# Full-height tail tiles, attention in every second slot, and a value product at the head of a stage

### Which function is being tuned?

```python
# 1: attention, 4 heads of 32, r = 8
phi = lambda x: outer(S1 @ x, S2 @ x).reshape(64)      # per token and head
kv, z = einsum('bhsf,bhsd->bhfd', phi(k), v), sum_s(phi(k))
x = (phi(q) @ kv) / (phi(q) @ z + 1e-6)                # [4, 1088, 128]
# 2: channel mix
xk = mu_k * x + (1 - mu_k) * x_prev                    # x_prev: the token before
xr = mu_r * x + (1 - mu_r) * x_prev
y  = sigmoid(xr @ w_r) * (relu(xk @ w_k) ** 2 @ w_v)   # w_k: 128 x 1024
# 3: token mix
h = relu(y @ w_in); u, v = h[..., :512], h[..., 512:]
v_n = (v - mean(v)) / sqrt(var(v) + 1e-6)
out = (u * (w_spatial @ v_n + b_spatial)) @ w_out      # w_spatial: 1088 x 1088
```

### What was edited?

The tails of keys, values and queries are treated as whole tiles of 128 rows: the values are padded with zeros in memory and loaded by one transfer, the last 64 columns of the key tile are cleared once, and each map and each feature product is one instruction. In stages with a token mix the steps of attention move from slots 0, 1, 3, 4 of a group to 0, 2, 4, 6 (`mix` stays in slot 7). Slot 12 has six of the token mix's sums where it had eight, and slots 19 and 20 have eight where they had seven. The first value product of a stage stands ahead of the first `up`, on TensorE, on ScalarE and in the order of the banks.

```diff
-USUAL = Attention(0, 1, 3, 4, 7)
+USUAL = Attention(0,2,4,6,7)
...
-STEPS.update({slot: n for slot, n in zip(SLOTS[HEAD_END + 1:], (8, 7, 7, 7, 7, 7, 7, 7, 7, 8))})
+STEPS.update({slot: n for slot, n in zip(SLOTS[HEAD_END + 1:], (6, 7, 7, 7, 7, 7, 7, 8, 8, 8))})
...
         for g, j in SLOTS:
+            o += [("v", 0)] if spatial and (g, j) == SLOTS[0] else []
             o.append(("up", g, j))
...
-            if spatial and (g, j) in V_SLOT:
+            if spatial and V_SLOT.get((g, j)):
...
-    kraw = put("kraw", [P, S], F32)
+    kraw = put("kraw", [P, NT * P], F32)
...
-            sp.dma_start(vraw[:, 0:FULL, :], vx[b, 0:FULL * P, :].rearrange("(t p) c -> p t c", p=P)) \
-              .then_inc(sm["v_in"], 16)
-            sp.dma_start(vraw[0:HALFT, FULL, :], vx[b, FULL * P:S, :]).then_inc(sm["v_in"], 16)
+            sp.dma_start(vraw[:, :, :], vx[b].rearrange("(t p) c -> p t c", p=P)).then_inc(sm["v_in"], 16)
...
# ScalarE: one copy for all three tiles
-            def maps(ab, pb, g):
-
-                tiles = 3 if g < NG - 1 else 2
...
+            def maps(ab, pb):
+
+                copy(ab[:, :, :, :].rearrange("p a t c -> p t a c"),
+                     pb[:, 0:192].rearrange("p (t a c) -> p t a c", a=2, c=H * R)).then_inc(sm["a_drained"], 1)
...
+                if spatial and at == 0:
+                    value_relu(0)
                 relu(g, j)
...
-                if spatial and at < NT:
+                if spatial and 0 < at < NT:
                     value_relu(at)
...
# VectorE: one product for all three tiles
+        v_.memset(kraw[:, S:NT * P], 0.0).then_inc(sm["cleared"], 1)
...
-            def features(ab, to, g, done):
-
-                for rows, t0, n in ([(P, 0, 3)] if g < NG - 1 else [(P, 0, 2), (HALFT, 2, 1)]):
...
+            def features(ab, to, done):
...
+                full = [P, 3 * H, R, R]
...
# TensorE, and in the same way in k_project, k_values, q_project, attend and x_back
-                        m = min(P, n - P * t)
-                        last = nc.tensor.transpose(pb[:, P * t:P * t + m], qp[0:m, t, P * p:P * p + P], ident[0:m, 0:m])
+                        last = nc.tensor.transpose(pb[:, P * t:P * t + P], qp[:, t, P * p:P * p + P], ident[:, :])
...
                 if at == 0:
                     carried_steps(at)
+                    if spatial:
+                        value_project(0)
                 up(g, j)
...
-                    if at < NT:
+                    if 0 < at < NT:
                         value_project(at)
```

More of the change, by code:

```diff
@@ L426, in load_k @@
             wait(sp, sm["kp_set"], b * NG)
-            sp.dma_start(kraw[:, :], kT[b]).then_inc(sm["k_in"], 16)
+            sp.dma_start(kraw[:, 0:S], kT[b]).then_inc(sm["k_in"], 16)
         def load_v(b):
@@ L505, in _ @@
             g_.memset(vn_bias[at:at + 1, :].bitcast(F32), 1.0).then_inc(sm["ones_set"], 1)
-        pool.wait_ge(sm["v_in"], 32)
+        pool.wait_ge(sm["v_in"], 16)
         for s in range(FULL):
@@ L586, in k_maps @@
                 wait(act, sm["kp_set"], kb * NG + g - 1)
-                maps(kab[(kb * NG + g) % 2 if kind != "full" else g % 2], pb, g)
-            def maps(ab, pb, g):
-                tiles = 3 if g < NG - 1 else 2
[L592 to L598, removed]
+                maps(kab[(kb * NG + g) % 2 if kind != "full" else g % 2], pb)
+            def maps(ab, pb):
+                copy(ab[:, :, :, :].rearrange("p a t c -> p t a c"),
+                     pb[:, 0:192].rearrange("p (t a c) -> p t a c", a=2, c=H * R)).then_inc(sm["a_drained"], 1)
             def q_maps(G, g):
@@ L603, in q_maps @@
                 wait(act, sm["qp_set"], G)
-                maps(qab, pb, (g + 1) % NG)
+                maps(qab, pb)
             def q_turned(G, n, g, p):
@@ L785, in _ @@
         v_.memset(sk[:, :], 0.0).then_inc(sm["cleared"], 1)
+        v_.memset(kraw[:, S:NT * P], 0.0).then_inc(sm["cleared"], 1)
         v_.memset(own_head[:, :], 0.0).then_inc(sm["cleared"], 1)
-        dve.wait_ge(sm["cleared"], 2)
+        dve.wait_ge(sm["cleared"], 3)
         for hh in range(2):
@@ L835, in k_features @@
                     low_wait(dve, i - 1, FULL)
-                features(kab[(kb * NG + g) % 2 if kind != "full" else g % 2], to, g, sm["kp_set"])
-            def features(ab, to, g, done):
-                for rows, t0, n in ([(P, 0, 3)] if g < NG - 1 else [(P, 0, 2), (HALFT, 2, 1)]):
[L841 to L847, removed]
+                features(kab[(kb * NG + g) % 2 if kind != "full" else g % 2], to, sm["kp_set"])
+            def features(ab, to, done):
+                a = ab[:, 0, :, :].rearrange("p t (h i) -> p (t h) i", i=R)
+                b = ab[:, 1, :, :].rearrange("p t (h j) -> p (t h) j", j=R)
+                dst = to[:, :, :].rearrange("p t (h i j) -> p (t h) i j", i=R, j=R)
+                full = [P, 3 * H, R, R]
+                v_.tensor_tensor(dst, a.unsqueeze(3).to_broadcast(full), b.unsqueeze(2).to_broadcast(full), ALU.mult) \
+                  .then_inc(done, 1)
             def kv_mask():
@@ L858, in q_features @@
                 drained(("q", g))
-                features(qab, qp, (g + 1) % NG, sm["qp_set"])
+                features(qab, qp, sm["qp_set"])
             def divide(G):
@@ L1119, in k_project @@
                 for t in range(3 * g, 3 * g + 3):
-                    n = min(P, S - P * t)
-                    last = mm(pb[0:n, 64 * (t % 3):64 * (t % 3) + 64], kraw[:, P * t:P * t + n], sk[:, :],
+                    last = mm(pb[:, 64 * (t % 3):64 * (t % 3) + 64], kraw[:, P * t:P * t + P], sk[:, :],
                               start=True, stop=True)
@@ L1127, in k_values @@
                 if g == 0:
-                    pe.wait_ge(sm["v_in"], 32 * (kb + 1))
+                    pe.wait_ge(sm["v_in"], 16 * (kb + 1))
                     wait(pe, sm["xtok_set"], (kb - 1) * NG + 2 if kind != "lead" else 0)
@@ L1132, in k_values @@
                 for t in range(3 * g, 3 * g + 3):
-                    n = min(P, S - P * t)
                     for p in range(PAIRS):
-                        last = mm(KV[:, KV_COL[p]:KV_COL[p] + VW], features[0:n, t % 3, P * p:P * p + P],
-                                  vraw[0:n, t, VW * p:VW * p + VW], start=(t == 0 and p == 0), stop=(t == NT - 1 and p == 1))
+                        last = mm(KV[:, KV_COL[p]:KV_COL[p] + VW], features[:, t % 3, P * p:P * p + P],
+                                  vraw[:, t, VW * p:VW * p + VW], start=(t == 0 and p == 0), stop=(t == NT - 1 and p == 1))
                 last.then_inc(sm["kv_full"], 1)
@@ L1144, in q_project @@
                 for t in range(3):
-                    m = min(P, n - P * t)
-                    last = mm(pb[0:m, 64 * t:64 * t + 64], qraw[:, P * t:P * t + m], sk[:, :], start=True, stop=True)
+                    last = mm(pb[:, 64 * t:64 * t + 64], qraw[:, P * t:P * t + P], sk[:, :], start=True, stop=True)
                 last.then_inc(sm["a_full"], 1)
@@ L1168, in attend @@
                     for t in range(3):
-                        m = min(P, n - P * t)
                         at = VW * (PAIRS * t + p)
-                        last = mm(Q[0:m, at:at + VW], qfT[p][:, P * t:P * t + m], kv[:, p, :], start=True, stop=True)
+                        last = mm(Q[:, at:at + VW], qfT[p][:, P * t:P * t + P], kv[:, p, :], start=True, stop=True)
                 last.then_inc(sm["nd_full"], 1)
@@ L1178, in x_back @@
                 for t in range(3):
-                    m = min(P, n - P * t)
-                    last = nc.tensor.transpose(pb[:, P * t:P * t + m], x_tok[0:m, t, :], ident[0:m, 0:m])
+                    last = nc.tensor.transpose(pb[:, P * t:P * t + P], x_tok[:, t, :], ident[:, :])
                 last.then_inc(sm["a_full"], 1)
@@ L1412 @@
         "kT": c(k.transpose(0, 1, 3, 2)).reshape(B, D, S),
-        "vx": c(np.concatenate([v_tokens, np.ones((B, S, PAIRS, 2), np.float32)], axis=3)).reshape(B, S, PAIRS * VW),
+        "vx": c(np.pad(np.concatenate([v_tokens, np.ones((B, S, PAIRS, 2), np.float32)], axis=3),
+                       ((0, 0), (0, NT * P - S), (0, 0), (0, 0)))).reshape(B, NT * P, PAIRS * VW),
         "s12": c(np.concatenate([np.concatenate([S1.T, S2.T], axis=1)] * H)),
```

### What did one profiled run look like?

One profiled execution on the slowest core, in us unless ns is written; L12 is line 12 of the kernel. 1 busy time (PEld: TensorE's weight loads), 2 busy tenths in 40 slices (PEclk: granted clock), 3 DMA queues, 4 the chain that ended last, 5 costly groups with the idle time before them and its releaser, 6 DMA issues.

```text
span 490.0 us, 7383 instructions
## 1 busy us (share of the span) xinstructions
PE 470.7 (96%) x2784; PEld 439.0 (90%) x2784; DVE 266.1 (54%) x567; ACT 242.7 (50%) x529; POOL 52.1 (11%) x97
## 2 busy tenths in 40 slices
PE   8989979899999999999999999999999999999996
PEld 8756758799999999979999999998899999899996
DVE  4366788984253457784255346986334446832121
ACT  2386588972324348874233436876234344522121
POOL 4300002320000001320000000421000003400000
PEclk9999999999999999999999999999999999999999
DMA  8970001002001001002000000000000000000000
GB/s 241 405 174 18 1 17 59 2 5 59 2 0 33 0 18 60 1 2 76 2 0 9 25 0 31 3 0 10 4 1 16 2 17 1 0 15 17 0 17 13
DMA packets 12290, 16.66 MB, mean 34 GB/s; under 512 B 1184, under 2 KB 10272, under 8 KB 12256
## 3 DMA queue, kind: packets, MB, share of 16 engines
q1 hardware_dynamic: 10656, 10.89, 7.3%
q0 software_dynamic: 1456, 5.30, 3.2%
q10 hardware_dynamic: 144, 0.00, 0.0%
HBM read 13.96 MB, written 2.23 MB: 33 GB/s over the span
## 4 chain that ended last, share of the span: by engine, by line
PE 77%; DVE 13%; DMA 4%; ACT 2%; issue 2%; POOL 0%; SPq 0%; DVEq 0%; POOLq 0%; ACTq 0%
PE bank L1096 21%; PE bank L1097 20%; PE bank L1098 20%; DMA raw_wout<-w_out 4%; PE bank L1171 3%; PE bank L1135 2%; PE bank L1158 2%; PE bank L1266 2%; PE bank L1267 2%; PE bank L1208 1%; DVE bn L950 1%; PE bank L1189 1%; DVE val L961 1%; PE bank L1121 1%; DVE vn_lo L968 1%
## 5 line engine op out<-in xcount | busy, mean ns | idle before, releaser
L1096 PE MATMUL bank<-ws_hi,vn_hi 128*128 128x384 f32 (+1 forms) x384 | 127.2, 331 | 2.5 <-DVE gt L977 1.4
L1098 PE MATMUL bank<-ws_hi,vn_lo 128*128 128x384 f32 (+1 forms) x384 | 126.2, 329 | 0.0
L1097 PE MATMUL bank<-ws_lo,vn_hi 128*128 128x384 f32 (+1 forms) x384 | 126.1, 328 | 0.0
L1096 PEld LDWEIGHTS bank<-ws_hi,vn_hi 128*128 128x128 f32 x384 | 72.1, 188 | 4.4 <-DVE vn_lo L968 2.0
L1097 PEld LDWEIGHTS bank<-ws_lo,vn_hi 128*128 128x128 f32 x384 | 72.2, 188 | 0.2
L1098 PEld LDWEIGHTS bank<-ws_hi,vn_lo 128*128 128x128 f32 x384 | 72.1, 188 | 0.0
L629 ACT ACTIVATE k<-bank 128x384 f32<-128x384 f32 (+1 forms) x96 | 45.1, 471 | 53.6 <-PE bank L1098 39.5
L664 ACT ACTIVATE u<-bank 128x384 f32<-128x384 f32 (+1 forms) x48 | 22.7, 474 | 70.8 <-PE bank L1098 70.6
L522 POOL TENSOR_TENSOR rstd<-mv,scalars 128x1 f32<-128x1 f32 x36 | 17.3, 480 | 366.1 <-DVE mv L954 366.1
L983 DVE TENSOR_TENSOR gt_lo<-gt,gt_hi 128x384 fp32r<-128x384 f32 (+1 forms) x48 | 25.6, 533 | 48.2 <-ACT gt_hi L538 48.1
L538 ACT ACTIVATE gt_hi<-gt 128x384 fp32r<-128x384 f32 (+1 forms) x48 | 24.1, 503 | 46.7 <-PE bank L1098 32.1
(11 more groups left out here) (129 smaller groups left out, 913.6 us busy)
## 6 DMA issues: line engine op xcount, KB each, us to landing
ws<-wsT POOLq DMA_DIRECT2D x8, 544.0 KB, 9.1
kraw<-kT SPq DMA_DIRECT2D x4, 544.0 KB, 4.2
vraw<-vx SPq DMA_DIRECT2D x4, 528.0 KB, 4.6
qraw<-qT SPq DMA_DIRECT2D x8, 192.0 KB, 2.7
outT<-ob SPq DMA_DIRECT2D x8, 192.0 KB, 1.9
qraw<-qT SPq DMA_DIRECT2D x4, 160.0 KB, 2.2
outT<-ob SPq DMA_DIRECT2D x4, 160.0 KB, 1.8
raw_half<-wsT POOLq DMA_DIRECT2D x2, 272.0 KB, 16.0
```

The lines of the kernel that those rows point to most:

```text
L1096: mm(dst, w[0], x[0], start=start, stop=False)
L1097: mm(dst, w[0], x[1], start=False, stop=False)
L1098: return mm(dst, w[1], x[0], start=False, stop=stop)
```

### What were the times without the change?

| | us |
|---|---|
| time, median of 3 runs (lowest, highest) | 492.7 (491.83, 492.9) |
| the profiled execution's own time | 491.76 |
| its span | 490.0 |
| TensorE busy | 470.7 (96%) |
| VectorE busy | 266.1 (54%) |
| ScalarE busy | 242.7 (50%) |
| chain that ended last, TensorE's share | 77% |

### What was expected?

The prediction took TensorE to set the pace. Gains of 2.0 and 0.9 us less costs of 0.6 and 0.6 us made 1.7 us less, 491.0 us, with a range of 488.8 to 493.4 us.

### Faster or slower?

Run time went down by 2.7%.

The changed kernel takes 479.12 us (478.68 to 479.54), beside 492.28 us for the kernel before in the same comparison: 13.2 us less, a ratio of 0.9729 with a 95% interval of 0.9708 to 0.975. The profiled execution took 479.26 us, its span is 477.5 us.

A forecast was written before the change was run, and what follows sets the result against it.

The forecast's parts named there:

- a cost of 0.6 us on TensorE: TensorE's small matmuls: tails of 128 rows cost at most 1.4 us, put down as 0.6 us because they overlap.
- Sixty small matmuls grow from 64 rows to 128: Tail matmuls on TensorE: those of `attend` take 271 ns against 247, so 60 at 24 ns cost 1.4 us at most.
- TensorE is busy for about 98% of a stage: Two undisturbed middle stages: TensorE sets the pace, so the change wins only what TensorE still waits for.
- 2.0 us for the query features: Wait for `qp`, 2.5 us in all: a second slot of distance removes nearly all in three token-mix stages, worth 2.0 us.
- 0.9 us for the value product: Stage starts: it fills 0.7 us of the first full stage's `xk_lo` wait and 0.16 us at the next, together 0.9 us.
- 0.6 us for new waits: Slot 12 behind `divide` and slot 22 between `x_back` and `mix`: possible new TensorE waits, 0.6 us for both.
- The feared one behind `divide` and the key features in slot 12: Slot 12: `divide` falls ahead of the key features and first gate's low part, needed early in slot 13; shares 0.6 us.
- The other, for `xk_lo` at a stage's end: Short slot 22 at a stage's end: `x_back` stands only one slot ahead of `mix`; shares 0.6 us.
- The price of 0.75 us for the key features: Slot 12: the key features, which `divide` of the second group now precedes, were priced at 0.75 us.
- one of the two short waits of 0.16 us: Start of the stage after the first full one: the value product fills 0.16 us of the wait there.

### Why was the prediction wrong?

**The main cause of the miss: the tails.** The prediction took the whole-height tails as a cost of 0.6 us on TensorE. Alone they made the kernel 5.8 us faster (486.27 beside 492.09 us). The step that failed reads "Sixty small matmuls grow from 64 rows to 128 ... at 24 ns each, and that is a bound". It compared the durations of single matmuls, 271 and 247 ns, and those overlap: the twelve whole instructions of `attend` take 1.25 us together, 0.10 us each. What counts is the step from a group's start to the next instruction's. The premise ahead of it failed with it, that TensorE is busy for about 98% of a stage and the change can win only what TensorE still waits for: busy time itself fell from 470.7 to 462.9 us, 7.8 of the 12.5 us by which the span shrank, because it had counted halts and restarts as work.

By steps, a group with 64-row tails lost 0.51 us in its six transposes (1.14 against 0.63, both behind a wait), 0.34 in `attend` (1.59 against 1.25), 0.26 in the values of the keys (1.52 against 1.25), 0.27 in `x_back` (0.52 against 0.25), and 0.16 each in the query product and the key product (0.74 against 0.59). That is 1.70 us in each of the two stages that have all six, and 1.28 us in the third, which has no keys: 4.7 us. With the tails alone, the stretch from the first full stage's query product to the end took 410.6 us where it had taken 415.2 us, so the trace has 4.6 us there. Where the other 1.2 us of the 5.8 us lie is not shown: the first batch has tails too, but that query product started at 75.06 us with the whole tails and at 74.81 us before.

What the loss is, the order of the tails shows: with the 64-row matmuls kept, but the two of a group placed next to one another, the transposes stepped 0.85 us instead of 1.14 and the kernel took 489.81 us beside 492.09 us. A matmul of 64 rows or columns is not slow; a change between it and whole ones makes TensorE halt. The halt can be seen in the weight loads (PEld), before and then after:

```profile
217.38 0.40 PEld L1158 LDWEIGHTS bank<-ident,qp 64*128 64x128 f32 x3 [0.17 <-issue]
217.96 0.14 PEld L1158 LDWEIGHTS bank<-ident,qp 64*128 64x128 f32 x1 [0.17 <-issue]
...
216.04 0.75 PEld L1148 LDWEIGHTS bank<-ident,qp 128*128 128x128 f32 x6
```

Ahead of each 64-row transpose the weight load stands idle for 0.17 us and waits for no other engine ("issue"); with whole tiles the six loads follow without such a gap. All of this stood in the trace of the kernel before, as groups of equal length with unequal steps; the list of the matmuls' waits has none of it, and the list of the weight loads' waits shows 1.5 us in nine places ahead of the transposes, 0.4 us in two after.

The Trainium skill says of tiling modes, on its page "TensorEngine Tiling (Array Packing)", section "Key Properties": "Changing tiling mode (not just tile) drains the TensorE". The traces agree, if a tile of 64 rows or columns counts as another mode than one of 128, and the 1.70 us per stage above are what it cost here. The instructions merged on ScalarE and VectorE have no visible part in it: with both taken in two pieces again the kernel took 486.62 us, against 486.27 us.

**The schedule's gain was undersized.** The prediction gave it 2.0 us for the query features, 0.9 us for the value product and took off 0.6 us for new waits, 2.3 us in all; alone it brought 6.4 us (485.65 beside 492.09 us). Its mechanisms were right: the wait for `qp` fell from 2.5 to 0.4 us, and the value product filled 0.7 us of the wait at the first full stage's start, here before and after:

```profile
73.51 0.41 PE L1096 MATMUL bank<-xk_hi,wk_hi 128*128 128x384 f32 x1 [1.68 <-DVE xk_lo L889]
...
72.26 0.41 PE L1090 MATMUL bank<-xk_hi,wk_hi 128*128 128x384 f32 x1 [0.98 <-DVE xk_lo L883]
```

Four sizes were off.

- A third wait was overlooked, 1.4 us for `gt`. Before, `attend` closed slot 11, so `divide` stood on VectorE ahead of the first gated product of slot 12, and TensorE's next sum needed that product. With `attend` in slot 12 the gate goes first, and the wait is absent from the trace after. In the kernel before:

```profile
231.52 0.56 DVE L870 TENSOR_TENSOR x_tok<-bank,den 128x384 f32<-128x384 f32 x1
231.99 0.55 DVE L977 TENSOR_TENSOR gt<-bank,u 128x384 f32<-128x384 f32 x1
...
232.59 0.44 PE L1096 MATMUL bank<-ws_hi,vn_hi 128*128 128x384 f32 x1 [0.25 <-DVE gt L977]
```

- A wait costs more than the profile lists: 1.09 us listed was 1.26 us from pace to pace, and the transposes behind it took 0.05 us longer.
- The waits in the first full stage shrank too, for `xk_lo` in its second group from 1.40 to 0.78 us and for `y` from 0.86 to 0.26 us; two waits behind ScalarE grew there by 0.8 us together, so this point is worth some 0.4 us.
- The new waits, 0.6 us in the prediction, did not come. The feared one behind `divide` and the key features in slot 12 does appear when the attention's slots are changed alone (1.7 us in three stages, 488.57 us beside 491.94 us). In the whole change TensorE has no wait there: the second gated product is then needed three sums into slot 13 instead of one. The other, for `xk_lo` at a stage's end, does not appear in any kernel with the later slots. (The price of 0.75 us for the key features was the mean of three shapes; a whole one takes 0.95 us.)

The value product alone was worth 1.6 us (490.32 beside 491.94 us), where the prediction had 0.9 us: it counted one of the two short waits of 0.16 us that go, and each of them, with its restart, had cost 0.39 us by the steps from start to start.

### What carries over to other kernels?

Pad a ragged last tile to the full 128 rows and columns when zeros do no harm, or at least put the short matmuls next to one another: the extra rows cost TensorE nothing that can be seen, the changes of shape cost 1.70 us in a stage with all six places. Price an instruction on a pipelined engine by the step to the next start, in a group with it and one without, and never by its own duration. And before moving a step on one engine, look at what stands behind it in the other engine's list.

### What did the hardware show?

Each change from whole tiles to 64 rows and back lost 0.26 to 0.27 us: two in the transposes 0.51 us, one in the values of the keys 0.26 us, one in `x_back` 0.27 us. Each change to 64 columns and back lost 0.16 to 0.17 us: two in `attend` 0.34 us, one in the query product 0.16 us. Between short tiles that stand next to one another nothing is lost: with the tails of `attend` placed so, the last short instructions came 0.06 us apart, where whole ones come 0.11 us apart. And not every short tile halts the engine. The bias product has 97 rows, and in the timeline of the kernel after it keeps the pace of its neighbours:

```profile
231.24 0.34 PE L1254 MATMUL bank<-ws_both,vn_hi 128*128 128x384 f32 x1
...
231.42 0.34 PE L1255 MATMUL bank<-ws_bias,vn_bias 97*128 97x384 f32 x1
231.60 0.34 PE L1090 MATMUL bank<-gt_hi,wout_hi 128*128 128x384 f32 x1
```

Both steps are 0.18 us. VectorE's feature product shows the other side of merging: the whole tail takes 954 ns in one instruction, where in two pieces of 690 and 410 ns it took 1.10 us; but in the whole change TensorE no longer waits for the features in the three stages, so the 0.15 us do not reach the end. With the slots as before they show in the wait for `qp` only, 2.0 us beside 2.2 us with two pieces.
